# A new order of TensorE's step in a fused attention and two-layer expert kernel on one core

**Profile.** One profiled execution on the slowest core, in us unless ns is written; L12 is line 12 of the kernel. 1 busy time (PEld: TensorE's weight loads), 2 busy tenths in 40 slices (PEclk: granted clock), 3 DMA queues, 4 the chain that ended last, 5 costly groups with the idle time before them and its releaser, 6 DMA issues.

```text
span 1245.2 us, 25164 instructions
## 1 busy us (share of the span) xinstructions
PE 1208.7 (97%) x8475; PEld 1072.1 (86%) x8475; DVE 779.9 (63%) x2314; ACT 540.9 (43%) x1289; POOL 626.5 (50%) x579
## 2 busy tenths in 40 slices
PE   6999999999999999999999999999999999999998
PEld 5777787888878898898998998998998998998997
DVE  5888989889898446876653553553553553553553
ACT  4776867777677444322322322422412412412420
POOL 4998757667676438616416416426326326326310
PEclk9999999999999999999999999999999999999999
DMA  4774747645455471112012012011011012022002
GB/s 135 256 272 146 285 160 241 218 117 213 175 188 209 185 289 56 36 46 69 17 52 68 11 57 67 7 60 67 3 64 67 1 66 67 0 67 67 0 0 76
DMA packets 72942, 130.25 MB, mean 105 GB/s; under 512 B 42016, under 2 KB 42016, under 8 KB 63648
## 3 DMA queue, kind: packets, MB, share of 16 engines
q1 hardware_dynamic: 72864, 129.27, 29.9%
HBM read 110.12 MB, written 19.14 MB: 104 GB/s over the span
## 4 chain that ended last, share of the span: by engine, by line
PE 78%; POOL 8%; DVE 6%; issue 5%; ACT 3%; DMA 0%; SPq 0%; ACTq 0%; DVEq 0%; POOLq 0%
PE banks L485 24%; PE banks L487 23%; PE banks L486 23%; POOL probs L1393 2%; PE banks L521 2%; PE banks L554 2%; PE banks L530 1%; POOL lower L1406 1%; POOL lower L1400 1%; POOL g_lo L1351 1%; POOL wd_lo L1356 1%; DVE upper_left L1034 1%; PE banks L547 1%; POOL wu_lo L1356 1%; ACT probs L790 1%
## 5 line engine op out<-in xcount | busy, mean ns | idle before, releaser
L1366 POOL TENSOR_TENSOR w_lo<-wu_raw,w_hi 128x512 fp32r<-128x512 f32 x64 | 83.2, 1311 | 383.0 <-ACT w_hi L885 383.0
L485 PE MATMUL banks<-xo_lo,w_hi 128*128 128x288 f32 x896 | 266.1, 297 | 2.3 <-DVE parts_f L1194 2.2
L486 PE MATMUL banks<-xo_hi,w_lo 128*128 128x288 f32 x896 | 264.4, 295 | 0.0
L487 PE MATMUL banks<-xo_hi,w_hi 128*128 128x288 f32 x896 | 263.5, 294 | 0.0
L1275 DVE SCALAR_TENSOR_TENSOR x<-banks,plan_e,x 128x512 f32<-128x512 f32 x126 | 94.6, 751 | 239.2 <-PE banks L487 237.9
L485 PE MATMUL banks<-wd_lo,h_hi 128*128 128x512 f32 x576 | 224.8, 390 | 0.0
L487 PE MATMUL banks<-wd_hi,h_hi 128*128 128x512 f32 x576 | 224.5, 390 | 0.0
L486 PE MATMUL banks<-wd_hi,h_lo 128*128 128x512 f32 x576 | 224.4, 390 | 0.0
L1194 DVE TENSOR_TENSOR parts_f<-banks,parts_f 128x288 f32<-128x288 f32 x320 | 145.2, 455 | 72.4 <-PE banks L487 70.0
L952 ACT ACTIVATE h_hi<-parts_f 128x288 fp32r<-128x288 f32 x192 | 84.9, 445 | 237.6 <-DVE parts_f L1194 237.4
L485 PEld LDWEIGHTS banks<-xo_lo,w_hi 128*128 128x128 f32 x896 | 167.9, 187 | 5.0 <-DVE parts_f L1194 2.7
(11 more groups left out here) (128 smaller groups left out, 2453.9 us busy)
## 6 DMA issues: line engine op xcount, KB each, us to landing
wu_raw<-in_moe_w_dram SPq DMA_DIRECT2D x32, 512.0 KB, 4.4
wd_raw<-in_moe_w_dram SPq DMA_DIRECT2D x32, 512.0 KB, 4.0
wu_hi<-kept_up_hi SPq DMA_DIRECT2D x14, 1024.0 KB, 5.5
wu_lo<-kept_up_lo SPq DMA_DIRECT2D x14, 1024.0 KB, 8.9
wd_hi<-kept_down_hi SPq DMA_DIRECT2D x14, 1024.0 KB, 6.3
wd_lo<-kept_down_lo SPq DMA_DIRECT2D x14, 1024.0 KB, 8.6
q_nat<-in_q_dram SPq DMA_DIRECT2D x64, 72.0 KB, 2.2
wu_raw<-in_moe_w_in_dram SPq DMA_DIRECT2D x8, 512.0 KB, 4.9
```

Of the source, the lines that this page charges most:

```text
L485: pe.matmul(to, a_hi, b_lo, start=first, stop=False, skip_group_check=added)
L486: pe.matmul(to, a_lo, b_hi, start=False, stop=False, skip_group_check=added)
L487: return pe.matmul(to, a_hi, b_hi, start=False, stop=last, skip_group_check=added)
L1366: pool.tensor_tensor(w1_lo[:, i], w1_operand(i), w1_hi[:, i].bitcast(F32), ALU.subtract).then_inc(lo_split["up"], 1)
```

**Timings so far.**

| what | before |
|---|---|
| device time, median of 3 (lowest to highest) | 1249.07 us (1247.74 to 1250.44) |
| the profiled execution, device time | 1247.27 us |
| its span | 1245.2 us |
| granted TensorE clock, mean | 1.00 |
| TensorE busy | 1208.7 us (97%) |
| VectorE busy | 779.9 us (63%) |
| ScalarE busy | 540.9 us (43%) |
| GpSimd busy | 626.5 us (50%) |

**Reference program.**

```python
scores = scale * np.matmul(q, k.transpose(0, 1, 3, 2))      # 2 x 8 heads, 576 x 576, head_dim 64
kth = np.partition(scores, -top_k, axis=-1)[..., -top_k:-top_k + 1]
scores = np.where(scores >= kth, scores, -1000000000.0)
attn = np.exp(scores - np.max(scores, axis=-1, keepdims=True))
attn = attn / (np.sum(attn, axis=-1, keepdims=True) + 1e-09)
x = np.matmul(attn, v)                                       # 1152 tokens x 512
h = x @ w_in                                                 # 512 x 2048
x = (h * (1.0 / (1.0 + np.exp(-h)))) @ w_out                 # 2048 x 512
...
for e in range(8):
    out += P[:, e:e + 1] * (np.maximum(x @ w1[e], 0.0) @ w2[e])
```

**Patch.** On TensorE, a step is put in the order: transposes of a new head (keys and queries), both slices of the gated layer, the ten small identity products of the first quarter, values, spreading of the inverse sums, transposes of the probabilities, scores. The scores are now those of tile step + 2, and the scores of tile 1 are computed ahead of the loop. The inverse sums are written by VectorE as a wide tile (128 by 64 or 128 by 128), which one transpose turns, where there were two or four products of a broadcast column with the identity. The outputs of the values land in the keys' bank of PSUM, behind the keys' columns, and no longer in the second bank of the transposed probabilities. Queries have two buffers instead of one. ScalarE's list is reordered likewise. In the first quarter, the pairwise minima are computed by one VectorE instruction and no longer by two integer instructions of GpSimd.

```diff
         kT = sb("kT", [P, H, KHALF], F32, early)
         qT = sb("qT", [P, QSLOTS, QT], F32, early)
         k_nat = sb("k_nat", [KROWS, 2, QC, 2, D], F32, early)
-        q_nat = sb("q_nat", [QROWS, QC, 2, D], F32, early)
+        q_nat = [sb("q_nat_0", [QROWS, QC, 2, D], F32, early)]
         v_nat = sb("v_nat", [P, H, KC, D], F32, early)
         scores = sb("scores", [P, 3, S], F32, early)
         upper = sb("upper", [P, 2, KHALF], F32, early)
...
         xt_lo = sb("xt_lo", [P, KD, QT], F32R, early)
         g_f32 = sb("g_f32", [P, GSLOTS, QT], F32, early)
         lower = sb("lower", [P, 2, KHALF], F32, early)
+        q_nat.append(sb("q_nat_1", [QROWS, QC, 2, D], F32, early))
+        inverse = sb("inverse", [P, 2, 2, D], F32, early)
         early.close()
 
         w1_hi = sb("w1_hi", [P, PRODUCTS, 2, HF], F32R)
...
                     need(sp, o_done, units_of_group(qr - 1, h // GROUP))
                     sp.dma_start(v_nat[:, h, 0:KF, :], v_h[b, h]).then_inc(arrived, 16)
                     sp.dma_start(v_nat[0:KTAIL, h, KF, :], v[b, h, KF * P:S, :]).then_inc(arrived, 16)
-                need(sp, heads_t, hh)
                 for c in range(2):
-                    sp.dma_start(q_nat[:, :, c, :], q_h[b, h, z]).then_inc(arrived, 16)
+                    sp.dma_start(q_nat[h % 2][:, :, c, :], q_h[b, h, z]).then_inc(arrived, 16)
 
             def load_half(stream, n, source, half):
...
             def transpose_probs(tile):
                 pe.wait_ge(exp_done, tile + 1)
                 need(pe, pT_copied, tile)
-                need(pe, o_copied, units_by(tile - 1))
                 for c in range(KC):
                     last = pe.transpose(ps_t[:, c // 4, P * (c % 4):P * (c % 4 + 1)],
                                         probs[:, tile % 2, P * c:P * (c + 1)], ident[:, :])
...
                 h, r = TILES[tile % NT]
                 pe.wait_ge(pT_copied, tile + 1)
                 need(pe, o_copied, unit)
+                pe.wait_ge(kq_ready, heads_by(tile + 5))
                 if r == REST_TILE:
                     for pp in range(2):
                         for c in range(KC):
                             for j in range(2):
                                 i = 2 * pp + j
-                                last = pe.matmul(ps_t[D * j:D * (j + 1), 1, XO + REST * pp:XO + REST * (pp + 1)],
+                                last = pe.matmul(ps_kq[D * j:D * (j + 1), 0, RO + REST * pp:RO + REST * (pp + 1)],
                                                  v_nat[0:keys_in(c), GROUP * h + i, c, :],
                                                  pT[0:keys_in(c), tile % 2, c, REST * i:REST * (i + 1)],
                                                  start=(c == 0), stop=(c == KC - 1))
                 else:
                     for c in range(KC):
                         for j in range(2):
-                            last = pe.matmul(ps_t[D * j:D * (j + 1), 1, XO:XO + P],
+                            last = pe.matmul(ps_kq[D * j:D * (j + 1), 0, RO:RO + P],
                                              v_nat[0:keys_in(c), h - 1 + j, c, :],
                                              pT[0:keys_in(c), (tile - 1 + j) % 2, c, :],
                                              start=(c == 0), stop=(c == KC - 1))
...
                     return
                 pe.wait_ge(rinv_ready, tile + 1)
                 need(pe, x_scaled, unit)
-                pe.wait_ge(kq_ready, heads_by(tile + 4))
-                if TILES[tile % NT][1] == REST_TILE:
-                    for pp in range(2):
-                        for j in range(2):
-                            i = 2 * pp + j
-                            last = pe.matmul(ps_kq[D * j:D * (j + 1), 1, RO + REST * pp:RO + REST * (pp + 1)],
-                                             stats[:, tile % 2, 35:36].to_broadcast([P, D]),
-                                             ident[:, REST * i:REST * (i + 1)], start=True, stop=True)
-                else:
-                    for j in range(2):
-                        last = pe.matmul(ps_kq[D * j:D * (j + 1), 1, RO:RO + P],
-                                         stats[:, (tile - 1 + j) % 2, 35:36].to_broadcast([P, D]), ident[:, :],
-                                         start=True, stop=True)
-                last.then_inc(r_done, 1)
+                pe.wait_ge(kq_ready, heads_by(tile + 5))
+                pe.transpose(ps_kq[:, 1, RO:RO + P], inverse[:, unit % 2, :, :].rearrange("p j d -> p (j d)"),
+                             ident[:, :]).then_inc(r_done, 1)
 
             def weights_there(stream, n):
...
             transpose_head(0, 0)
             transpose_head(1, 0)
             scores_of(0)
+            scores_of(1)
             for step in STEPS:
+                transpose_head(head_at(step + 2), units_by(step - 4))
                 silu_slice(slice_at(step, 0))
+                silu_slice(slice_at(step, 1))
                 if step < NT + FIRST_SLICE:
-                    keep_clock(ps_m[:, 1, 0:P], 4)
-                if step + 1 < ALL:
-                    scores_of(step + 1)
+                    keep_clock(ps_m[:, 1, 0:P], 10)
                 if 0 <= step - 3 < ALL:
                     weigh_values(step - 3)
-                if 0 <= step - 3 < ALL:
                     spread_sums(step - 3)
-                silu_slice(slice_at(step, 1))
-                if step < NT + FIRST_SLICE:
-                    keep_clock(ps_m[:, 1, 0:P], 6)
                 if 0 <= step - 2 < ALL:
                     transpose_probs(step - 2)
-                transpose_head(head_at(step + 2), units_by(step - 3))
+                if step + 2 < ALL:
+                    scores_of(step + 2)
 
 
             def column_sums(round_):
...
                 if r == REST_TILE:
                     need(act, xt_lo_done, KD * (tile // NT - 1) + 2 * h + 2)
                     act.copy(xt_f32[:, 2 * h:2 * h + 2, 2 * P:QT],
-                             ps_t[:, 1, XO:XO + 2 * REST].rearrange("p (c n) -> p c n", c=2)).then_inc(o_copied, 1)
+                             ps_kq[:, 0, RO:RO + 2 * REST].rearrange("p (c n) -> p c n", c=2)).then_inc(o_copied, 1)
                 else:
                     need(act, xt_lo_done, KD * (tile // NT - 1) + h // 2 + 1)
-                    act.copy(xt_f32[:, h // 2, P * r:P * (r + 1)], ps_t[:, 1, XO:XO + P]).then_inc(o_copied, 1)
+                    act.copy(xt_f32[:, h // 2, P * r:P * (r + 1)], ps_kq[:, 0, RO:RO + P]).then_inc(o_copied, 1)
 
             def split_output(qr, a):
...
             for step in STEPS:
                 if 0 <= step - 3 < ALL:
                     copy_pT(step - 3)
+                if step + 1 < ALL:
+                    copy_scores(step + 1)
+                copy_kq(head_at(step + 2))
                 g_high(slice_at(step - 1, 0))
+                g_high(slice_at(step - 1, 1))
                 if step % NT == 3 and NT <= step < ALL + NT:
                     split_output(step // NT - 1, 2)
                 take_slice(slice_at(step, 0))
-                if step + 1 < ALL:
-                    copy_scores(step + 1)
                 if 0 <= step - 2 < ALL:
                     exp_scores(step - 2)
                 if 0 <= step - 1 < ALL:
                     scale_max(step - 1)
-                g_high(slice_at(step - 1, 1))
+                if 0 <= step - 2 < ALL:
+                    guard_sum(step - 2)
+                take_slice(slice_at(step, 1))
+                if step < ALL + 22:
+                    split_pieces(pieces_at(step, 0))
                 if 0 <= step - 3 < ALL:
                     copy_output(step - 3)
-                if 0 <= step - 2 < ALL:
-                    guard_sum(step - 2)
-                if step < ALL + 22:
-                    split_pieces(pieces_at(step, 0))
                 if 0 <= step - 1 < ALL:
                     penalise(step - 1)
                 if step < ALL + 22:
                     split_pieces(pieces_at(step, 1))
-                take_slice(slice_at(step, 1))
-                copy_kq(head_at(step + 2))
                 if step % NT == 17 and step < ALL:
                     split_output(step // NT, 0)
                 if step == ALL + 5:
...
                 dve.wait_ge(s_copied, tile + 1)
                 need(dve, lower_ready, tile - 1)
+                if tile < NT:
+                    need(dve, lower_topped, 2 * (tile - 1))
+                    dve.tensor_tensor(lower[:, tile % 2, :], ps_s[:, 0, 0:KHALF], scores[:, tile % 3, KHALF:S],
+                                      ALU.min).then_inc(lower_ready, 1)
                 dve.tensor_tensor(upper[:, tile % 2, :], ps_s[:, 0, 0:KHALF], scores[:, tile % 3, KHALF:S],
                                   ALU.max).then_inc(folded, 1)
...
                                   accum_out=st[:, 33:34]).then_inc(kth_ready, 1)
 
             def invert_sum(tile):
-                st = stats[:, tile % 2, :]
+                k = tile % NT % GROUP_TILES
```

(22 more changed lines are left out.)

**After the run.** The kernel needs nearly the same time, 0.49% more.

| what | before | after |
|---|---|---|
| device time, median of 5 (lowest to highest) | 1249.07 us (1247.66 to 1250.86) | 1255.26 us (1255.1 to 1255.43) |
| ratio to before, 95% interval | | 1.0049 (1.0038 to 1.0060) |
| span of the profiled execution | 1245.2 us | 1253.1 us |
| VectorE busy | 779.9 us | 807.3 us |
| GpSimd busy | 626.5 us | 596.9 us |

The kernel became slower by 0.49%, about 6.2 us, where 11 us less was forecast. The spans of the two profiled executions, both at a mean granted clock of 1.00, lie 7.9 us apart; executions of the kernel before at a mean clock of 0.997 took some 2 to 3 us longer than those at 1.00, and its median mixes the two.

A forecast was written before the change was run, and what follows sets the result against it. Only the first 420 us could move, limited by the start's query wait, then GpSimd and VectorE, then VectorE and TensorE alternately. Savings of 2.5 + 3 + 6 = 11.5 us took 1249.07 to about 1238 us, range 1229 to 1246.

The forecast's parts named there:

- at most 0.1 us: VectorE's wider reciprocal: at most 0.1 us more for 64 columns, about 1 us in all where VectorE is the limit.
- with what the order saves in waits: After the first quarter, VectorE and TensorE alternate as limit: 6 us saved from the transposes, including waits the order saves.
- The transpose: Spreading inverse sums on TensorE: one transpose takes about a quarter of 0.44 us, saving 0.33 us for 30 units, 10 us.
- The first quarter: GpSimd is freed and VectorE limits next: steps go from about 5.45 to 5.3 us, 18 steps giving some 3 us.
- The start: Second head's queries wait 2.40 us on one shared buffer; with two, first scores come about 2.5 us earlier.
- The rival: VectorE limits everywhere: minima and reciprocals add some 8 + 4 us, less GpSimd's relief of perhaps 5, about 1256 us; slower 0.08.

**Why the prediction was wrong.**

**The main cause is the reciprocal.** The forecast priced a reciprocal of 64 columns by an elementwise instruction of VectorE, "at most 0.1 us" more than one column. It takes 0.54 us, and 0.93 us for 128 columns, against 0.15: 0.39 us more in 64 tiles and 0.78 us in 8, 31 us of VectorE's time where about 7 us (72 times 0.1) were the bound. With the reciprocal cut to one column and all else of the change kept, the kernel took 1247.11 us, 0.17% less than before, where the change took 0.49% more. So in the new order this term alone, about 8 us, turns a small gain into the loss. The Trainium skill, page "VectorE: DVE Perf Modes", section "First, the fixed hardware budget", says that Reciprocal is an iterative division on two slices of the pipe with a repeat count of 8. The page gives no time for a column; the trace has (934 - 541) / 64 = 6.1 ns, where a pairwise maximum of 288 columns takes 450 ns in all.

**The order was counted as a gain and is a loss.** The forecast took 6 us from the three quarters behind the first (tiles 18 to 71, from GpSimd's subtraction for the one to that for the other) "with what the order saves in waits". With the order, the outputs' bank and the second query buffer alone the kernel took 1254.64 us, 0.48% more than before (up to about 2 us of it with a lower clock in the first quarter). Its VectorE had no more work, but tiles 18 to 71 took 303.44 us against 296.61. Two waits grew there: TensorE's for the low part of the gated values, from 3.6 to 8.3 us, and VectorE's for outputs and their spread sums, from 5.5 to 32.5 us. The order did save waits as well: VectorE had stood 19.8 us on scores and gated values and now stood 2.9, so that all its idle time grew by 10 us, from 28.9 to 39.0. Leaving out the wait for the low part takes 6.6 us of tiles 18 to 71 from the changed kernel and 3.1 us from the kernel before, so by the traces some 3.5 us of the order's price go with that wait; by the times, 7.2 us against 4.5, the difference is hardly clear of the noise. The rest isn't isolated: with the second slice put back behind the values, the waits for outputs fell to a quarter and the time only by about 0.14%, inside the intervals. Transposes of a head first, scores last and two tiles ahead, ScalarE's new list and the outputs' bank were not tried one by one. The new list has one wait of its own, 48.3 us of ScalarE's copy of the scores on GpSimd, where it was 2.2; it can't be the whole loss, since a kernel that kept it (50.5 us), with the narrow reciprocal and without the wait for the low part, took 1240.43 us.

**Whether the two are dear together is open.** The same wide reciprocal and transpose cost 0.10%, about 1.3 us, in the old order and 0.37%, about 4.6 us, in the new one; the stretch of tiles 18 to 71 grew by 2.6 and 4.4 us. In both, VectorE's idle time took up 17.5 us of the added work (28.9 us before became 11.4 with the two in the old order; 38.8 us with the change's order and minima but a narrow reciprocal and products became 21.3 with the change), of 20.1 us in the old order and 21.9 in the new one. So no run shows that the new order's waits take up less.

**The transpose saves less.** The forecast had a transpose at a quarter of the 0.44 us of the four records that it replaces, a saving of 0.33 us for each of 30 units, 10 us, of which it took 6. Its record takes 0.33 us, not 0.11. Products put back for the transpose, with the narrow reciprocal, raised TensorE's busy time in tiles 18 to 71 by 5.5 us (285.17 to 290.64) and cost 2.7 us.

**The first quarter.** That GpSimd is relieved and VectorE next was right: of 20 us from 60 on, GpSimd fell to 14.20, VectorE rose to 19.85. The forecast's sum had a slip: its own 4.85, 0.45 and 0.1 us make a step of 5.40 us and not 5.3, so 18 steps from 5.45 give 0.9 us and not 3. The quarter became 0.4 us shorter. With the reciprocal of one column it was 1.9 us shorter than before (94.11 against 96.05), so the wide one took 1.5 us of that. In the new order with the narrow reciprocal, moving the minima gains 4.8 us (1254.64 to 1249.85), partly the clock's.

**The start.** The forecast had the second head's queries wait 2.4 us for one buffer. The second buffer brought the first scores 0.9 us earlier: these queries are the last of a row of issues of some 0.5 us each, so the buffer was only part of what held them. Nothing of it reached the first subtraction, which began at 22.01 us where it had begun at 21.56.

**The rival was nearer than the forecast.** The forecast's strongest rival had VectorE as the limit everywhere and 1256 us, close to the measured 1255.26. But it, too, priced the reciprocal at 4 us in all, and did not have the order's cost. Its sum came out by luck, by errors of opposite sign. What was right in it is that VectorE's added work costs time; that VectorE is the limit everywhere is not so, since leaving out a wait of TensorE's gained 7.2 us in the changed kernel.

From kernel to kernel, tiles 18 to 71 went this way: the order +6.8 us, the transpose for products -2.6 (303.44 to 300.86, with the minima's move before this stretch), the wide reciprocal +6.6, together +10.8. The whole time went, by the ratios: the order +0.48%, the minima on VectorE -0.36%, the transpose -0.29%, the wide reciprocal +0.66%, together +0.49%. The first quarter, the start and the steps behind tile 71 give back 2.9 us, nearly all of it behind tile 71, where the kernels with the new order take 827 to 829 us and those with the old one 830 to 831. No run shows why.

**What to carry to other kernels.**

Price an instruction by a row of its own kind: a reciprocal widened from 1 to 64 columns to spare matrix products cost the kernel some 8 us and the spared products gave back 2.7. Spread after the division, not before it, when the value is the same in all columns. Before reordering an engine's list, follow each product's chain over the other engines back to its place: a consumer moved forward in its step, ahead of what ScalarE and GpSimd can have ready, waits (here 8.3 us on low parts instead of 3.6). A wait that falls may only move: count an engine's whole idle time and the step, not one wait.

**What the runs showed of the hardware that was not expected.**

VectorE's reciprocal took 151 ns for 1 column, 541 ns for 64 and 934 ns for 128, 6.1 ns a column, while a pairwise maximum of 288 columns took 450 ns in all. A 128 by 128 transpose of f32 took 328 ns on TensorE by its record. TensorE's granted clock was at its lower level, 0.50, from 104 to 106 us in the run with the order alone, after TensorE had been busy for 0.63 of the 2 us from 100; it was back at 1.00 from 108 us.
